# Attention of the next chunk in bursts between the experts' tiles, instead of all attention first

### What is the reference?

```python
# B, H, S, D = 4, 8, 768, 48; N = B*S = 3072 tokens, 384 = H*D channels, float32
for t in range(S):                       # linear attention with a decaying state
    cur = einsum('bhd,bhe->bhde', u * k[t], v[t])
    y[t] = einsum('bhd,bhde->bhe', r[t], state + cur)
    state = w[:, :, None] * state + einsum('bhd,bhe->bhde', k[t], v[t])
x = y as [3072, 384]
p = domain_probs / (domain_probs.sum(-1) + 1e-9)      # 4 experts
x = sum over e of p[:, e:e+1] * (relu(x @ w1[e]) @ w2[e])   # w1[e] 384x1024, w2[e] 1024x384
h = x @ w_in                                          # 384x2048
out = (h * cos(h)) @ w_out                            # 2048x384
```

### What was edited?

The kernel is laid out block by block. Only chunk 0's attention comes first, as two pairs of groups whose levels alternate. Then for each block of 512 tokens come its 32 expert tiles (stage M) and, one block behind, its 16 second-layer tiles (stage G). A pair of the next chunk's groups gives one burst of small products after each expert tile: a level, a product with the values, or the state sums. The levels now go from 1 up to 64, and K and R are rescaled in place after each level, on all channels of the tile; the u term is a second set of keys in the level of size 1. A pair of groups has 112 products of 64 columns, 40 of 128 columns and 16 of 48 columns for the state.

Every unit of weights is loaded and split again for each block: 72 times instead of 12. The down sums have one set of three banks instead of two, and each sum covers a whole expert (8 tiles) or the whole second layer (16 tiles) instead of 4 tiles. In the second layer ScalarE now makes the first step of the angle, out of the PSUM bank, and VectorE reads the hidden values from PSUM. The program is written out for all 288 tiles, without loops.

Its core (TensorE's order and products, VectorE's updates and angle, the splits):

```diff
-            levels(0, 0, warm=True)
-            keep_warm(1)
-            pe.wait_ge(ones_done, 1)
-            u_sums(0, 0)
-            keep_warm(1)
-            with pe.Fori(0, NC - 1) as c:
-                for q in range(Q):
-                    levels(c, q + 1)
-                    values(c, q, False)
-                    u_sums(c, q + 1)
-            for q in range(Q):
-                if q < Q - 1:
-                    levels(NC - 1, q + 1)
-                if q == Q - 1:
-
-                    pe.wait_ge(merged_dve, RING + 4 * Q * NC - 2)
-                    pe.wait_ge(w_ready, PW)
-                    pe.wait_ge(x_ready, KT * 2)
-                    for k in range(2):
-                        up_product(k, 0, k, 0)
-                values(NC - 1, q, True)
-                if q < Q - 1:
-                    u_sums(NC - 1, q + 1)
-            unit(0, 0, first=True)
-            with pe.Fori(0, (UNITS - 2) // 2) as i:
-                unit(2 * i + 1, 1)
-                unit(2 * i + 2, 0)
-            unit(UNITS - 1, 1)
-            for k in range(LAG):
-                down_product(TILES * UNITS - LAG + k, 1, 2 * FT - LAG + k, final=k == LAG - 1)
...
+STAGES = [("M", 0), ("M", 1), ("G", 0), ("M", 2), ("G", 1), ("M", 3), ("G", 2), ("M", 4), ("G", 3), ("M", 5),
+          ("G", 4), ("G", 5)]
...
+def burst_at(kind, c, k):
+
+    if kind != "M":
+        return None
+    if c == 0 and k == 0:
+        return (1, 10)
+    if c == NC - 1 or k == 0:
+        return None
+    p, i = divmod(k - 1, 16)
+    if i > 10 or i == 7 or (i == 10 and c + 1 == NC - 1):
+        return None
+    return (2 * (c + 1) + p, i)
...
+            def level(P, i):
+                d, p = divmod(P, 2)
+                b = 1 << i
+                for gi in range(2):
+                    q = 2 * p + gi
+                    if i == 0:
+                        pe.wait_ge(kab, 4 * P + 2 * gi + 2)
+                        pe.wait_ge(r_in[q], 32 * (d + 1))
+                    else:
+                        pe.wait_ge(k_upd, ku_n(P, i - 1, gi))
+                        pe.wait_ge(r_upd[gi], ru_n(P, i - 1))
+                    if i in (2, 3) and gi == 0:
+                        pe.wait_ge(m_dve, md_n(P, 0, i - 2))
+                    if i >= 4 and gi == 0:
+                        pe.wait_ge(m_dve, md_n(P, i - 3))
+                    at_bank = level_bank(P, i, gi)
+                    r = R[q]
+                    for a in range(B):
+                        if i == 6:
+                            col = gi * 2 * C + a // 2 * C
+                            last = nc.tensor.matmul(ps[a % 2 * HC:(a % 2 + 1) * HC, at_bank, col:col + C],
+                                                    K[q][:, a, 0:HC], r[:, :, a, HC:C], start=True, stop=True)
+                            continue
+                        for j in range(2):
+                            rows = slice(j * HC, (j + 1) * HC)
+                            moving = r[:, :, a, rows].rearrange("p h (n t i) -> p h n t i", t=2, i=b)
+                            if i == 0:
+                                for s, keys in enumerate((kB(P, gi), kA(P, gi))):
+                                    col = s * 2 * C + a * HC
+                                    last = nc.tensor.matmul(ps[rows, at_bank, col:col + HC], keys[:, a, rows],
+                                                            moving[:, :, :, s, 0], start=True, stop=True)
+                                continue
+                            col = gi * 2 * C + a * HC
+                            last = nc.tensor.matmul(ps[rows, at_bank, col:col + HC], K[q][:, a, rows],
+                                                    moving[:, :, :, 1, :], start=True, stop=True)
+                    last.then_inc(lv, 1)
...
+            def values(P, gi):
+                d, p = divmod(P, 2)
+                q = 2 * p + gi
+                if gi == 0:
+                    pe.wait_ge(a_done, 2 * (P + 1))
+                    pe.wait_ge(m_act, ma_n(P, 6))
+                    if d:
+                        pe.wait_ge(st_new, 4 * (P - 1))
+                pe.wait_ge((vn1_in if P == 1 else vn_in)[gi], 16 if P == 1 else loads_n(P))
+                pe.wait_ge(r_upd[gi], ru_n(P, 6))
+                for a in range(B):
+                    at_cols = slice(a * C, (a + 1) * C)
+                    if d:
+                        for par in range(2):
+                            rows = slice(par * HP, par * HP + D)
+                            nc.tensor.matmul(ps[rows, y_bank(P, gi), at_cols], state[:, q, a, rows], R[q][:, par, a, :],
+                                             start=True, stop=False, skip_group_check=True)
+                    for par in range(2):
+                        rows = slice(par * HP, par * HP + D)
+                        last = nc.tensor.matmul(ps[rows, y_bank(P, gi), at_cols], vN(P, gi)[:, a, rows],
+                                                a_sb(P)[:, gi * 2 * B + 2 * a + par, :], start=d == 0, stop=True,
+                                                skip_group_check=True)
+                last.then_inc(pv, 1)
...
+            def up(t):
+                kind, c, k, before = TILE[t]
+                n, ft = divmod(t, FT)
+                if ft == 0:
+                    pe.wait_ge(up_rdy, PW * (n + 1))
+                if k == 0:
+                    pe.wait_ge(x_ready if kind == "M" else x2_ready, KT * (c + 1))
+                if kind == "M":
+                    if t == 1:
+                        pe.wait_ge(nat_done, 1)
+                    if t >= 2:
+                        pe.wait_ge(bank_free, t - 3 if k < 2 and before == "G" else t - 1)
...
+                for i in range(KT):
+                    col = i * FU + ft * 128
+                    hi = w_split[:, n % 2, UP_HI, col:col + 128]
+                    lo = w_split[:, n % 2, UP_LO, col:col + 128]
+                    for j, (w, x) in enumerate(((hi, x_hi), (hi, x_lo), (lo, x_hi))):
+                        last = nc.tensor.matmul(ps[:, up_bank(t), :], w, x[:, i, :], start=i == 0 and j == 0,
+                                                stop=i == KT - 1 and j == 2)
+                last.then_inc(h_up, 1)
+            def down(t):
+                kind, c, k, before = TILE[t]
+                n, ft = divmod(t, FT)
+                run = PER_E if kind == "M" else GT
+                first, final = k % run == 0, k % run == run - 1
+                pe.wait_ge(dn_rdy, PW * n + (1, 2, 3, 3)[ft])
+                if kind == "M":
+                    pe.wait_ge(bank_free, t + 1)
+                else:
+                    pe.wait_ge(g_lo, G_NO[t] + 1)
+                for m in range(KT):
+                    if first and t:
+                        if k:
+                            pe.wait_ge(ev_m, KT * (E * c + k // PER_E - 1) + m + 1)
+                        elif before == "M":
+                            pe.wait_ge(ev_m, KT * (E * (TILE[t - 1][1] + 1) - 1) + m + 1)
+                        else:
+                            pe.wait_ge(ev_g, KT * TILE[t - 1][1] + m + 1)
+                    col = ft * DM + m * 128
+                    hi = w_split[:, n % 2, DN_HI, col:col + 128]
+                    lo = w_split[:, n % 2, DN_LO, col:col + 128]
+                    for j, (w, h) in enumerate(((hi, h_hi), (hi, h_lo), (lo, h_hi))):
+                        last = nc.tensor.matmul(ps[:, 2 + m, :], w, h[t % HB][:, :], start=first and j == 0,
+                                                stop=final and j == 2)
+                    if final and m < KT - 1:
+                        last.then_inc(acc_m if kind == "M" else acc_g, 1)
+                last.then_inc(h_down, 1)
...
+            for i in range(7):
+                for P in range(2):
+                    level(P, i)
+                if i == 2:
+                    pe.wait_ge(consts_in, 32)
+                    pe.wait_ge(pw_chain, 8)
+                    for q in range(Q):
+                        last = nc.tensor.transpose(ps[:, 1, q * 128:q * 128 + PR], pw_dn[0:PR, q, :],
+                                                   ident_sb[0:PR, :])
+                    last.then_inc(nat_t, 1)
+            for P in range(2):
+                for gi in range(2):
+                    values(P, gi)
+            for t in range(TILES):
+                up(t)
+                if t >= LAG:
+                    down(t - LAG)
+                work_now = burst_at(*TILE[t][:3])
+                if work_now:
+                    burst(t, *work_now)
+            for t in range(TILES - LAG, TILES):
+                down(t)
...
+            def update_k(P, i, gi):
+                q = 2 * (P % 2) + gi
+                dve.wait_ge(lv, lv_n(P, i, gi))
+                if i:
+                    dve.wait_ge(k_upd, ku_n(P, i - 1, gi))
+                else:
+                    dve.wait_ge(kab, 4 * P + 2 * gi + 2)
+                v = halves(flat(K[q]), 1 << i, 0)
```

(211 more changed lines are left out.)

1308 lines of the change are left out of this document (561 added, 747 removed).

### What does the profiler show before the change?

One profiled execution on the slowest core, in us unless ns is written; L12 is line 12 of the kernel. 1 busy time (PEld: TensorE's weight loads), 2 busy tenths in 40 slices (PEclk: granted clock), 3 DMA queues, 4 the chain that ended last, 5 costly groups with the idle time before them and its releaser, 6 DMA issues.

```text
span 1498.8 us, 25029 instructions
## 1 busy us (share of the span) xinstructions
PE 1421.2 (95%) x8646; PEld 1129.3 (75%) x8646; DVE 959.9 (64%) x1230; ACT 638.9 (43%) x1280; POOL 477.2 (32%) x424
## 2 busy tenths in 40 slices
PE   7788787999999999999999999999989999999998
PEld 4565655788888888888888888888767777877886
DVE  7989998443333334333433343335699999999998
ACT  7889998311111111111111112122455555555654
POOL 8989998310110110101101101011244344344322
PEclk9989998999999999999999999999999999999999
DMA  4444443211011110110111101001000000000011
GB/s 144 144 139 138 142 151 125 73 38 40 14 35 41 37 35 14 42 35 14 35 42 35 35 14 42 35 14 35 28 0 21 21 20 22 0 21 0 1 63 64
DMA packets 24264, 73.13 MB, mean 49 GB/s; under 512 B 4128, under 2 KB 4256, under 8 KB 24224
## 3 DMA queue, kind: packets, MB, share of 16 engines
q1 hardware_dynamic: 24080, 72.64, 14.8%
q10 hardware_dynamic: 144, 0.00, 0.0%
HBM read 63.15 MB, written 4.77 MB: 45 GB/s over the span
## 4 chain that ended last, share of the span: by engine, by line
PE 59%; issue 16%; DVE 13%; ACT 7%; POOL 4%; DVEq 0%; POOLq 0%; ACTq 0%
PE ps L1040 28%; PE ps L1050 27%; DVE ang_tmp L871 4%; POOL h_lo L456 3%; ACT r_late L501 3%; ACT a_half L525 2%; DVE h_ang L878 2%; DVE h_ang L868 1%; POOL w_split L420 1%; DVE a_half L752 1%; DVE h_ang L866 1%; DVE k_sc L705 1%; PE ps L985 1%; PE ps L1013 1%; PE ps L932 1%
## 5 line engine op out<-in xcount | busy, mean ns | idle before, releaser
L1050 PE MATMUL ps<-h_hi,w_split 128*128 128x512 f32 x1728 | 584.1, 392 | 19.9 <-POOL h_lo L456 19.9
L1040 PE MATMUL ps<-x_hi,w_split 128*128 (+1 forms) x1728 | 590.1, 396 | 0.0
L791 DVE SCALAR_TENSOR_TENSOR h_lo<-ps,h_hi 128x512 fp32r<-128x512 f32 x192 | 132.7, 691 | 488.5 <-ACT h_hi L600 488.5
L1050 PEld LDWEIGHTS ps<-h_hi,w_split 128*128 128x128 f32 x1728 | 324.4, 188 | 103.7 <-POOL h_lo L456 32.1
L600 ACT ACTIVATE h_hi<-ps 128x512 fp32r<-128x512 f32 x192 | 114.7, 597 | 641.1 <-PE ps L1040 641.1
L1040 PEld LDWEIGHTS ps<-x_hi,w_split 128*128 128x128 f32 x1728 | 324.5, 188 | 77.3 <-issue 0.2
L1040 PE MATMUL ps<-x_lo,w_split 128*128 (+1 forms) x864 | 342.1, 396 | 0.0
L1050 PE MATMUL ps<-h_lo,w_split 128*128 128x512 f32 x864 | 336.6, 390 | 0.0
L420 POOL TENSOR_TENSOR w_split<-w_raw,w_split 128x512 f32 (+1 forms) x72 | 102.1, 1420 | 698.5 <-ACT w_split L552 698.5
L456 POOL TENSOR_TENSOR h_lo<-h_ang,h_hi 128x512 fp32r<-128x512 f32 x96 | 124.4, 1295 | 287.8 <-ACT h_hi L622 287.8
L394 POOL TENSOR_TENSOR r_sc<-rk,pw_up 48x256 f32<-48x256 f32 x192 | 190.6, 1007 | 16.9 <-DVE dp_sum L681 3.8
(11 more groups left out here) (82 smaller groups left out, 1169.4 us busy)
## 6 DMA issues: line engine op xcount, KB each, us to landing
rk<-rk_groups SPq DMA_DIRECT2D x24, 768.0 KB, 4.3
vv<-v_groups SPq DMA_DIRECT2D x24, 512.0 KB, 3.4
p_bc<-p_rows SPq DMA_DIRECT2D x48, 256.0 KB, 3.1
w_raw<-w_up SPq DMA_DIRECT2D x12, 768.0 KB, 4.8
w_raw<-w_dn SPq DMA_DIRECT2D x12, 768.0 KB, 5.4
out<-acc SPq DMA_DIRECT2D x5, 768.0 KB, 3.7
x_raw<-y_sb SPq DMA_DIRECT2D x36, 96.0 KB, 2.4
x_raw<-y_sb SPq DMA_DIRECT2D x12, 64.0 KB, 2.0
```

The lines of the kernel that those rows point to most:

```text
L791: nc.vector.scalar_tensor_tensor(h_lo[k % HB][:, :], ps[:, k % 2, :], 0.0, h_hi[k % HB][:, :].bitcast(F32), ALU.max, ALU.subtract).then_in ...
L1040: last = nc.tensor.matmul(ps[:, k % 2, :], up(parity, w, i, k % FT), x[:, i, ds(col, TB)], start=i == 0 and n == 0, stop=i == KT - 1 and n ...
L1050: last = nc.tensor.matmul(ps_acc[half][:, m, :], down(parity, w, ft, m), h[k % HB][:, :], start=ft == 0 and n == 0, stop=ft == FT - 1 and ...
```

### How fast was the old version?

| quantity | value |
|---|---|
| measured time, median of 3 runs | 1505.04 us (1502.18 to 1507.45) |
| span of the profiled execution | 1498.8 us |
| PE busy | 1421.2 us (95%) |
| PEld busy | 1129.3 us (75%) |
| DVE busy | 959.9 us (64%) |
| ACT busy | 638.9 us (43%) |
| POOL busy | 477.2 us (32%) |
| HBM read | 63.15 MB |

### Faster or slower?

The edit saved 3.8% of the run time.

| | before | after |
|---|---|---|
| measured time, median | 1505.99 us (4 runs, 1502.18 to 1507.45) | 1446.68 us (4 runs, 1445.82 to 1449.32) |
| span of the profiled execution | 1498.8 us | 1444.0 us |

The ratio is 0.9615, with a 95% interval of 0.9592 to 0.9638: the kernel became faster by 59 us. (The time before has one more run than the table ahead of the prediction.) The prediction was 1428 us, with a range of 1392 to 1475.

What follows compares the result with a forecast made beforehand. It took TensorE to bound the dense part, and the old attention to wait for operands. 65 + 1193 + 130 + 12 + 10 + 12 = 1422 us, plus 6 from span to time: 1428 us, range 1392 to 1475.

Steps and rivals of the forecast that it cites:

- no engine was full in the old attention: Attention before the change: fills the first 265 us or so, no engine full, TensorE waiting for scaled operands.
- The exposed start: Chunk 0's attention, the only part still ahead of the dense products: 65 us, about 10 until first operands are ready.
- The dense part: The 5184 dense products, all kept and bound by TensorE at 230 ns each: 1193 us, untouched by the change.
- The bursts: Small attention products between expert tiles: ten pairs cost only TensorE's product time, 130 us (up to 170), plus 10 for starts.
- The second layer: VectorE drops to about 3.6 us per tile, GpSimd's splits fill most of one: 12 us, stage changes included.
- The way to the other side: GpSimd's splits or late weights delay every tile 0.4 us, bursts run slow with waits: about 1590 us; slower had 0.05.
- tail: End of the kernel: 12 us.
- The 6 us from span to time: Added to the summed span of 1422 us to get the measured time, 1428 us.

### Why was the prediction right?

**The main cause.** The kernel became 59 us faster because five sixths of the attention no longer runs in the open, where TensorE waited for its operands. Before, 20 groups between 54 and 265 us took 211 us, 21.1 us for two, with TensorE busy 167.8 us at a mean granted clock of 0.92. Now two groups cost 15.4 us, spread over 16 expert tiles in which TensorE never stops (153.80 busy of 153.80 us in the first expert stage). With the same bursts put back to back after one tile, the kernel took 1552.3 us instead of 1446.7: 26 us for two groups. The first block's 59.5 us stay exposed. In sum the attention went from 269.2 us to 59.5 + 151.8 = 211.3 us, and that is 58 us. The dense products gave 19 us more, and the rest of the span took 22 us back, where the weight splits alone cost 39 us in the second layer. That makes the 55 us between the two profiled spans, 1498.8 and 1444.0 us.

The prediction said that no engine was full in the old attention. The trace shows three that nearly were, by the busy time of the kernel before from 54 to 265 us:

```profile
54.00:265.00 211.00, 167.80 (x2828) 126.29 (x2824) 193.44 (x327) 193.27 (x504) 189.34 (x194) 0.92 0.41 135
```

VectorE, ScalarE and GpSimd were busy 193, 193 and 189 of 211 us. That suggests that TensorE waited for engines with hardly any time to spare, and that spreading helps because a pair's updates now have 80.7 us to be done in.

**Not the leaner attention by itself.** Where chunk 0's two pairs alternate in the open, from 12.2 to 51.5 us, they take 19.7 us a pair. That is 1.4 us under the 21.1 us of before, or 14 us for ten pairs, against the 58 us that the placement of all ten pairs and the first block brought together. It is a rough comparison: chunk 0 has no products with a state, and its mean granted clock was 0.83. The old attention placed between the tiles was not tried, so what the leaner form adds to the placement stays open.

**The exposed start** was put at 65 us and took 59.5 us. But the first tiles behind it were left out of the sum: TensorE waits 5.0 us for the state's update, until 72.8 us, and 59.5 to 76.4 us ran at a mean granted clock of 0.70. The nine up products of the first tile took 4.2 us, not 2.04: the step between TensorE's two levels, 1.2 and 2.4 GHz. TensorE had stood idle for 8.0 us just before. The Trainium skill, "TensorE: Matmul & The Clock Gate", section "What's actually happening", names the same two rates; the trace agrees, with a factor of 2.05 between the two times.

**The dense part** was taken over at 230 ns a product, 1193 us. The kernel before did make its tiles in 4.147 us, which is that number. The changed kernel makes them in 4.080 us, because the up products fell from 2.10 to 2.04 us for nine: 19 us that the prediction did not have. The up products before took their columns at a register's offset within loops and now have fixed addresses; that this is the cause was not tried.

**The bursts** were put at 130 us plus 10 us for starts, and cost 151.8 us. The sum is nearly right, and its two parts are wrong in opposite directions. A product of 64 columns costs 58 ns in a burst, not the 69 ns that came from dividing one row of the trace by its 16 products; such a row also holds the whole last record, 0.22 us long. By the trace a pair's products take 11.6 us, not 13: 112 x 58, 40 x 109 and 16 x 45 ns. A burst's fixed price is about 0.37 us, not 0.1 us. Two measurements give it: a tile with a level's 16 products took 5.39 us, and one with two of them left took 4.68 us. Over 98 bursts this is some 36 us, a quarter of what the bursts cost.

**The second layer** is the mis-sized term: it got 12 us together with the stage changes, and the splits alone cost 39 us. The prediction saw that VectorE would be relieved (busy 98% before, 69% after, 51.27 of 74.50 us) and that GpSimd's splits would fill most of a tile. It compared only loads, and those fit: in the stage GpSimd was busy 55.36 of 74.50 us. What failed is the order. GpSimd takes a tile's gated low part first and the weight splits behind it, so that a split whose input is ready stands behind a wait for ScalarE. The timeline of the changed kernel shows the two ends of it: GpSimd idle for 2.34 us and then busy without a pause, and a stop of TensorE of 2.73 us that ends 17.6 us later, at 424.80 us:

```profile
403.61 1.29 POOL L477 TENSOR_TENSOR w_split<-wu_raw,w_split 128x512 fp32r<-128x512 f32 x1
407.24 1.29 POOL L504 TENSOR_TENSOR h_lo<-ang,h_hi 128x512 fp32r<-128x512 f32 x1 [2.34 <-ACT h_hi L661]
408.50 3.98 POOL L493 TENSOR_TENSOR xacc<-xacc,stage 128x512 f32<-128x512 f32 x3
412.42 1.49 POOL L483 TENSOR_TENSOR w_split<-wd_raw,w_split 128x512 fp32r<-128x512 f32 x1
...
424.80 0.50 PE L1074 MATMUL ps<-x_hi,w_split 128*128 128x512 f32 x1 [2.73 <-POOL w_split L477]
```

After the stop the nine up products took 3.38 us instead of 2.04, at a granted clock of 0.72 in that stretch of 4 us. With the splits moved ahead of the gated low part and nothing else changed, the kernel took 1415.3 us, 31 us less; with the splits nearly left out, 1407.4 us; with only the 4 us of sums moved from GpSimd to VectorE, 1445.4 us, no clear gain. The Trainium skill, "PSUM — Partial Sum Buffer", section "Engine vs sequencer instructions", says that the queues of ScalarE, VectorE and GpSimd are strict FIFO. The trace agrees: ScalarE had made the high part for the down split of 412.42 us by 404.26 us, and the split passed neither the wait nor the operations ahead of it.

**The way to the other side**, late weights in every tile and slow bursts with waits, did not come in the expert stages: TensorE has not one wait for weights in the 153.8 us of the first, although GpSimd has 69.7 us of work there and the weights are fetched for every block (102 GB/s over the span).

**How much was luck.** The span was put at 1422 us and came to 1444.0, 22 us more. The exposed start came out 5.5 us below its term and the dense part 18 us; the bursts with their starts came out 12 us above theirs, and the second layer, stage changes, first tiles and tail together 34 us above the 24 us put on them. So errors of 46 us one way were half hidden by 23 us the other way. The 6 us from span to time were too many as well: run by run the two differ by about 2 us.

### What carries over to other kernels?

Dependent small work whose rounds are short against a dense tile can go between the tiles one round at a time: then it costs TensorE its own products and a start of about 0.4 us, here 15.4 us for what took 21.1 us alone. Fewer and larger bursts should save starts, as long as the update between two of them fits into the tiles that lie between; this was not tried. An engine's load in a stage says little about whether it delivers in time: look for idle time in front of an operation while something behind it in the same queue is ready, and put what is ready first.

### What did the runs show of the hardware?

A small float32 product leaves two records of TensorE. In a burst whose products go in turn to the lower and the upper 64 rows of PSUM, the records start in pairs, 7 ns apart: every 58 ns for 64 columns, every 109 ns for 128 (four records of two products are 0.22 us apart), and every 45 ns for 48. Where a burst had only products of one half, the records started one by one, again 58 ns apart. So a product of 64 columns has 58 ns to itself beside a partner and 117 ns without one. Products with at most 64 output rows are worth ordering by turns. The first nine products after a burst took 2.26 us instead of 2.04.

VectorE's subtraction of the rounding constant (128x512, in SBUF alone) took 989 ns on average in the first second-layer stage and 650 ns where GpSimd's splits were nearly left out:

```profile
L877 DVE TENSOR_SCALAR turn<-turn 128x512 f32<-128x512 f32 x13 | 12.9, 989 | 14.5 <-ACT turn L648 14.5
```

```profile
L880 DVE TENSOR_SCALAR turn<-turn 128x512 f32<-128x512 f32 x15 | 9.8, 650 | 14.6 <-ACT turn L651 14.6
```

Its operations that read PSUM kept their time (681 and 681 ns for the second step of the angle). With the splits moved ahead of the gated low part the subtraction took 1074 ns, and the kernel was 31 us faster all the same, so its slowness is not what delayed the stage. The Trainium skill, "SBUF — State Buffer", section "SBUF: two separate sides", says that VectorE and GpSimd share a pair of ports that one of them holds for a whole instruction, VectorE only in some of its operations; the means agree with it, and don't prove it.
